# Level scores of a block of linear attention: two 64-row tiles for each pair of heads, fewer columns of K at the three largest levels

## The chip, the cores and the metric

The kernel runs on one core of a Trainium2 chip. The metric is the device time of one execution in microseconds, from the first to the last instruction of that core. Before the change it is 1202.37 us in the median of three runs (1200.03 to 1205.33).

## What is computed

Three layers follow each other. The first is a linear attention with a decay for each channel; batch 4, 8 heads, 768 time steps, 48 channels for each head:

```python
for t in range(S):
    cur = np.einsum('bhd,bhe->bhde', u[None] * kt, vt)
    y[:, :, t] = np.einsum('bhd,bhde->bhe', rt, state + cur)
    state = wt[:, :, :, None] * state + np.einsum('bhd,bhe->bhde', kt, vt)
```

Its output, 3072 tokens of 384 channels, goes through a gated layer (`sigmoid(x @ w_gate) * (x @ w_val) @ w_out`, width 1536) and a second one (`elu(x @ w_in) @ w_out`, width 2048). All is float32.

## The kernel before

**Blocks and units.** Time is cut into NB = 6 blocks of P = 128 steps. The attention of a block is done for two batches at a time, so a block has two halves (`hf`), and this text calls the pair of block and half a unit: there are 12. Within a unit there are G = 8 pairs of heads, four for each of two batches (`b` = 0, 1). A pair of heads stands on 128 partitions, the first head on partitions 0 to 63 (48 used) and the second on 64 to 127 (`e` = 0, 1).

**Levels.** Inside a block the scores between times are built in levels. At level li the 128 times are cut into runs of 2L, L = 2^li; each time in a second half of a run gets its score with each time in the first half of the same run. Between levels R (the queries) of the second halves and K of the first halves are multiplied by products of the decays, so that the next level's product comes out right. R is updated on VectorE (`next_level_r`, L819 to L829), K on GpSimd (`next_level_k`, L450 to L457). Level 0 only updates.

**The stages of a unit**, each with `b` = 0 and then 1: Tw, Tk, Tr (TensorE transposes w, k, r from `nat` into PSUM, ScalarE evacuates), L1 to L6 (score products, L536 to L546), KT (transposes K back), Y (scores times V plus R times the state ST), S (the new state).

**A score step** L1 to L6 does four products, one for each pair of heads: K of the pair, 128 partitions x 128 columns, is loaded as weights, and the second halves of R are streamed, 64 columns of each head, 128 in all. R has two copies of its columns, one for each head, with zeros on the other head's partitions (evacuated by two ScalarE copies of 64 partitions, L685 and L686, zeros from a memset at the start, L950), so that one product gives both heads' scores side by side in one PSUM bank:

```python
Rb = R[:, g].rearrange("q e (i two l) -> q e i two l", two=2, l=L)
last = mm(bank[b][:, p * P:(p + 1) * P].rearrange("p (e i l) -> p e i l", e=2, l=L),
          K[:, g, :], Rb[:, :, :, 1, :], start=True, stop=True)
```

A float32 product is recorded as two weight loads and two matmuls. After a step VectorE updates R for the next level with two instructions, one for each head's partitions (L828), and then, at L1 to L3, copies the scores into A where a mask is set (`copy_predicated`, L853, one instruction for the whole bank). At L4 to L6 ScalarE copies them (L697: 4, 2 and 1 instructions). A has the layout pair, head, time. At L6 the update of R is written to RP, which lies on W and has both heads together, and ScalarE copies the rest of it there (L704), for the product with the state (L565).

**Banks.** Attention has three PSUM banks, used in turn (`attn_bank`, L218): use m goes to bank m mod 3, and TensorE waits in `bank_free` (L496 to L518) until use m - 3 has been read: scores by `d_mask` (VectorE) or `a_score` (ScalarE). The other five banks belong to layer 1.

**Order.** Each engine has a written order. `FIRST` (L84) is block 0 of attention alone, with nothing between its steps. `MIXED` (L79 to L83) puts the 48 steps of the next block's attention between the thirds of layer 1's groups; a third is three products of 512 columns in the program's F32R type (L606, L615), and two thirds, rarely three, lie between two attention steps. MIXED runs once in full for block 1 of attention, where VectorE and ScalarE also split the layer's weights into high and low parts (`split_w1`, L915 and L728), and four times as a loop (L657), for blocks 2 to 5. Then layer 1 of the last block runs alone, and layer 2 follows (L661). VectorE in the mixed blocks also multiplies the gate (L907) and takes the low parts of h (L897).

Of the kernel before, what the change touches and what calls it, by code (L numbers as in the profile page):

```python
# [13 lines left out]
def build(nc, r, k, v, w, u, w_gate, w_val, w_out, w2_in, w2_out, out):  # L14

# [16 lines left out]
    P = 128  # L32
# [19 lines left out]
    assert ATT_BLK % NBK == 0  # L52
# [14 lines left out]
    AT = {use_of(*x): x for x in ORDER}  # L67

# [33 lines left out]
    with ctx:  # L102
# [13 lines left out]
        K = RKW[:, 2 * G * P:3 * G * P].rearrange("p (g t) -> p g t", g=G)  # L116
        W = RKW[:, 3 * G * P:4 * G * P].rearrange("p (g t) -> p g t", g=G)
        KM = K
        RP = W
        A = sb("A", [P, G, 2, P])  # L120
# [23 lines left out]
        masks = sb("masks", [P, NM - 1, P // 2])  # L144
# [26 lines left out]
        a_score, a_rp = sem("a_score"), sem("a_rp")  # L171
# [46 lines left out]
        def attn_bank(hf, name, i):  # L218
            return ATTN + use_of(hf, name, i) % NBK
# [115 lines left out]

# [51 lines left out]
        def _(pool):  # L387
# [7 lines left out]
            for li in range(1, NM):  # L395
                L = 2 ** li
                m = masks[:, li - 1, :].rearrange("p (i l) -> p i l", l=L)
                gp.affine_select(out=m, in_=m, compare_op=ALU.is_ge, fill=0.0, base=0,
                                 pattern=[[-2 * L, P // (2 * L)], [0, L]], channel_multiplier=1).then_inc(p_masks, 1)
            pool.wait_ge(p_masks, NM - 1)  # L400
            for li in range(1, NM):
                L = 2 ** li
                m = masks[:, li - 1, :].rearrange("p (i l) -> p i l", l=L)
                gp.affine_select(out=m, in_=m, compare_op=ALU.is_ge, fill=0.0, base=L - 1,
                                 pattern=[[2 * L, P // (2 * L)], [0, L]], channel_multiplier=-1).then_inc(p_masks, 1)
# [87 lines left out]
        def _(pe):  # L493
            mm = nc.tensor.matmul

            def bank_free(n, hf, name, i):  # L496

                m = use_of(hf, name, i) - NBK
                if m < 0:
                    n, m = n - 1, m + ATT_BLK  # L500
                    if isinstance(n, int) and n < 0:
                        return
                ph, pname, pi = AT[m]
                q = 2 * n + ph
                if pname[0] == "T":
                    pe.wait_ge(a_evac, EVAC * q + 2 * STAGES.index(pname) + pi + 1)
                elif pname == "KT":
                    pe.wait_ge(a_evac, EVAC * q + 6 + pi + 1)
                elif pname[0] == "L" and int(pname[1:]) >= NM:
                    pe.wait_ge(a_score, level(q, int(pname[1:]) - NM, pi, NL - NM))  # L510
                elif pname[0] == "L":
                    pe.wait_ge(d_mask, level(q, int(pname[1:]) - 1, pi, NM - 1))
                elif pname == "Y":
                    pe.wait_ge(d_y, 2 * q + pi + 1)
                elif pname == "S":
                    pe.wait_ge(d_s, 4 * q + 2 * pi + 2)
                else:
                    pe.wait_ge(d_xlo, KC * n + pi + 1)  # L518

            def attention(n, hf, name, b):  # L520
# [15 lines left out]
                elif name[0] == "L":  # L536
# [4 lines left out]
                    bank_free(n, hf, name, b)  # L541
                    for p, g in enumerate(pairs):
                        Rb = R[:, g].rearrange("q e (i two l) -> q e i two l", two=2, l=L)
                        last = mm(bank[b][:, p * P:(p + 1) * P].rearrange("p (e i l) -> p e i l", e=2, l=L),  # L544
                                  K[:, g, :], Rb[:, :, :, 1, :], start=True, stop=True)
                    last.then_inc(s_att, 1)  # L546
                elif name == "Y":
# [3 lines left out]
                    else:  # L551
                        assert AT[use_of(hf, name, 0) - NBK] == (hf, f"L{NL - 1}", 1)
# [114 lines left out]
        def _(act):  # L667
# [3 lines left out]
            def attention(n, hf, name, b):  # L671
                q = 2 * n + hf
                if name[0] == "T" or name == "KT":
# [8 lines left out]
                    if x == 0 and isinstance(n, int) and n == 0 and hf == 0 and b == 0:  # L682
                        act.wait_ge(d_zero, 6)
# [327 lines left out]
```

## Time and profile before

| | us |
|---|---|
| median of three runs | 1202.37 |
| profiled execution, span | 1203.3 |
| TensorE matmuls busy | 1155.1 (96%) |
| TensorE weight loads busy | 1006.2 (84%) |
| VectorE busy | 669.5 (56%) |
| ScalarE busy | 472.2 (39%) |
| GpSimd busy | 295.5 (25%) |

Engines are named PE (matmul), PEld (weight load), DVE (VectorE), ACT (ScalarE), POOL (GpSimd). A tile is given as output<-input with the program's names; RKW holds R, K and W. Matmuls are pipelined and their ends are modelled, so a row's duration is longer than the distance to the next start; that distance is the pace. Attention of block 0 ends near 90.8 us, and the blocks after it end near 224.5, 346.3, 468.1, 590.0 and 711.8 us.

### The profile page before, as it was taken

The page shows a single profiled execution, that of the slowest core. Times are in us where ns is not written, and L with a number is a line of the kernel's source. Part 1 is how long each engine was busy: PE and PEld are TensorE (multiplying, and loading weights), DVE is VectorE, ACT ScalarE, POOL GpSimd, SP SyncE. Part 2 cuts the span into 40 slices and gives each one's busy share as a digit, 9 for nine tenths or more (in the row PEclk, how much of TensorE's full clock was granted, in tenths as well). Part 3 has the DMA queues.
Part 4 walks back from the last instruction along what each step waited for, and adds up shares of the span by engine and source line. Part 5 has one row for each costly group of instructions (what it writes and reads, how often), then busy time and mean ns, then how long its engine had stood idle before and what let it go on. Part 6 is the DMA issues. An engine that isn't in the chain of part 4 may idle for free.

```text
span 1203.3 us, 18133 instructions
## 1 busy us (share of the span) xinstructions
PE 1155.1 (96%) x6336; PEld 1006.2 (84%) x6336; DVE 669.5 (56%) x1044; ACT 472.2 (39%) x889; POOL 295.5 (25%) x290
## 2 busy tenths in 40 slices
PE   5778998999999999999999999999999999999999
PEld 4666777888888888888888888889999899899998
DVE  8777868494839393939393933354433334343433
ACT  2433444333333333333333333365544545454543
POOL 5563434143615351535153520000000000000000
PEclk9879998999999999999999999999999999999999
DMA  5451624122312231133204004220100101010000
GB/s 85 80 95 44 106 65 86 40 37 30 54 40 27 38 48 43 20 45 39 53 12 54 0 19 138 66 71 23 52 0 12 40 0 52 0 52 0 26 0 26
DMA packets 153413, 51.80 MB, mean 43 GB/s; under 512 B 126624, under 2 KB 148768, under 8 KB 153376
## 3 DMA queue, kind: packets, MB, share of 16 engines
q1 hardware_dynamic: 153376, 51.33, 21.0%
q8 instruction: 20, 0.33, 0.1%
q14 instruction: 17, 0.14, 0.0%
HBM read 41.88 MB, written 9.44 MB: 43 GB/s over the span
## 4 chain that ended last, share of the span: by engine, by line
PE 82%; DVE 11%; issue 4%; ACT 2%; DMA 0%; POOL 0%; DVEq 0%; SPq 0%; POOLq 0%; ACTq 0%
PE ps L606 21%; PE ps L639 17%; PE ps L631 16%; PE ps L615 10%; PE ps L544 7%; DVE RKW L828 6%; PE ps L560 3%; PE ps L534 3%; PE ps L565 2%; PE ps L573 2%; DVE hl L897 1%; DVE A L853 1%; DVE WS L917 1%; ACT RKW L669 1%; PE ps L581 1%
## 5 line engine op out<-in xcount | busy, mean ns | idle before, releaser
L606 PE MATMUL ps<-xh,WS 128*128 128x512 f32 x864 | 251.3, 408 | 1.6 <-DVE xl L888 1.6
L669 ACT ACTIVATE hh<-work 128x512 fp32r<-128x512 f32 x168 | 106.4, 633 | 287.5 <-DVE work L907 205.5
L544 PEld LDWEIGHTS ps<-RKW 128*128 128x128 f32 x1152 | 157.2, 203 | 59.1 <-DVE RKW L828 38.8
L544 PE MATMUL ps<-RKW 128*128 128x128 f32 x1152 | 167.6, 293 | 34.2 <-DVE RKW L828 34.0
L639 PE MATMUL ps<-WS,hh 128*128 128x384 f32 x768 | 198.0, 339 | 0.5 <-DVE hl L897 0.5
L828 DVE TENSOR_TENSOR RKW<-RKW,WL 64x256 f32<-64x256 f32 x288 | 186.1, 646 | 16.1 <-PE ps L544 13.7
L606 PEld LDWEIGHTS ps<-xh,WS 128*128 128x128 f32 x864 | 155.1, 190 | 30.7 <-issue 1.8
L897 DVE TENSOR_TENSOR hl<-work,hh 128x512 fp32r<-128x512 f32 x168 | 133.0, 791 | 85.3 <-ACT hh L669 84.3
L631 PE MATMUL ps<-xh,WS 128*128 128x512 f32 x576 | 164.2, 397 | 0.0
L615 PE MATMUL ps<-hh,WS 128*128 128x512 f32 x432 | 161.6, 411 | 0.4 <-DVE hl L897 0.3
L934 DVE SCALAR_TENSOR_TENSOR work<-work,ps 128x512 f32<-128x512 f32 x96 | 66.0, 688 | 172.2 <-ACT work L757 172.2
L456 POOL TENSOR_TENSOR RKW<-RKW,WL 128x256 f32<-128x256 f32 x144 | 111.0, 771 | 189.1 <-PE ps L544 189.1
L639 PEld LDWEIGHTS ps<-WS,hh 128*128 128x128 f32 x768 | 140.8, 188 | 8.7 <-DVE hl L897 1.0
L639 PE MATMUL ps<-WS,hl 128*128 128x384 f32 x384 | 129.9, 338 | 0.0
L606 PE MATMUL ps<-xl,WS 128*128 128x512 f32 x432 | 129.1, 407 | 0.0
L631 PEld LDWEIGHTS ps<-xh,WS 128*128 128x128 f32 x576 | 107.4, 188 | 18.8
L716 ACT ACTIVATE work<-ps 128x512 f32<-128x512 f32 x72 | 43.1, 599 | 155.8 <-PE ps L606 155.0
L755 ACT ACTIVATE work<-ps 128x512 f32<-128x512 f32 x96 | 57.2, 596 | 115.3 <-PE ps L631 115.3
L615 PEld LDWEIGHTS ps<-hh,WS 128*128 128x128 f32 x432 | 81.7, 189 | 17.3 <-DVE hl L897 1.3
L669 ACT ACTIVATE RKW<-ps 128x512 f32<-128x512 f32 (+1 forms) x120 | 70.9, 594 | 53.2 <-PE ps L534 52.8
L669 ACT ACTIVATE A<-ps 16x128 f32<-16x128 f32 (+2 forms) x168 | 57.9, 345 | 82.5 <-PE ps L544 81.0
L907 DVE TENSOR_TENSOR work<-work,ps 128x512 f32<-128x512 f32 x72 | 49.5, 688 | 72.6 <-PE ps L606 48.8
(67 smaller groups left out, 1324.7 us busy)
## 6 DMA issues: line engine op xcount, KB each, us to landing
nat<-in_w_dram SPq DMA_DIRECT2D x24, 192.0 KB, 3.7
nat<-in_k_dram SPq DMA_DIRECT2D x24, 192.0 KB, 4.8
nat<-in_r_dram SPq DMA_DIRECT2D x24, 192.0 KB, 5.2
V<-in_v_dram SPq DMA_DIRECT2D x24, 192.0 KB, 4.5
x_scratch<-work SPq DMA_DIRECT2D x6, 768.0 KB, 3.5
nat<-x_scratch SPq DMA_DIRECT2D x6, 768.0 KB, 5.2
out_dram<-Yt SPq DMA_DIRECT2D x5, 768.0 KB, 3.9
RKW<-in_moe_w_in_dram SPq DMA_DIRECT2D x16, 192.0 KB, 2.4
```

What stands on the lines that cost most here:

```text
L456: gp.tensor_tensor(Kb[:, :, :, 0, :], Kb[:, :, :, 0, :], Wb[:, :, :, 1].to_broadcast([P, PR, P // (2 * L), L]), ALU.mult).then_inc(p_k, 1)
L544: last = mm(bank[b][:, p * P:(p + 1) * P].rearrange("p (e i l) -> p e i l", e=2, l=L), K[:, g, :], Rb[:, :, :, 1, :], start=True, stop=True)
L606: last = mm(ps[:, VAL if val else GATE, :], gate_w(a, val, j, c), xp[b][:, c, :], start=(i == 0 and c == 0), stop=(i == 2 and c == KC - 1))
L615: last = mm(ps[:, ACC + i, :], down_w(a, j, i), hp[b][:, j % 2, :], start=(j == 0 and at == 0), stop=(j == F1 - 1 and at == 2))
L631: last = mm(ps[:, UP2 + j % 4, :], up2_w(a, j, c), xp[b][:, c, :], start=(i == 0 and c == 0), stop=(i == 2 and c == KC - 1))
L639: last = mm(ps[:, ACC2 + b, 0:HD], hp[ap][:, j % 2, b * P:(b + 1) * P], down2_w(wp, j), start=(j == 0 and i == 0), stop=(j == F2 - 1 and i ...
L669: return nc.scalar.activation(o, i, ACT.Copy)
L755: nc.scalar.activation(sig, ps[:, UP2 + j % 4, :], ACT.Relu, scale=-1.0).then_inc(a_relu, 1)
L828: last = tt(out_R, Rb, Wb[rows, :, :, 0].to_broadcast([HP, PR, P // (2 * L), L]), ALU.mult)
L897: tt(hl[:, j % 2, :], h, f32(hh[:, j % 2, :]), ALU.subtract).then_inc(d_lo, 1)
L907: tt(h, sig, ps[:, VAL, :], ALU.mult).then_inc(d_h, 1)
L934: nc.vector.scalar_tensor_tensor(h, sig, -1.0, ps[:, UP2 + j % 4, :], ALU.add, ALU.max).then_inc(d_elu, 1)
```

## The change

R, K and W each hold 128 columns for a pair, R no longer twice and no longer with zeros. A score step does eight products, one for each head, whose operands stand on that head's 64 partitions only; the two heads' scores go to two different PSUM banks, 256 columns in each. At levels 4, 5 and 6 the weights are the first 112, 96 and 96 columns of K. The update of R is one VectorE instruction on 128 partitions, at level 6 in place as well, so RP, its ScalarE copies and their semaphore are gone, and so is the memset of R. A has the layout head, pair, time; the masks are four times as wide; the masked copy and ScalarE's copies read both banks in one instruction, as many instructions as before. A score step takes two places in the turn of the three banks, and `bank_free` waits for both.

```diff
+    SLOTS = []
+    for x in ORDER:
+        SLOTS += [x] * (2 if x[1][0] == "L" else 1)
+    assert len(SLOTS) % NBK == 0
...
-        RKW = sb("RKW", [P, 4 * G * P])
-        R = RKW[:, 0:2 * G * P].rearrange("p (g e t) -> p g e t", g=G, e=2)
+        RKW = sb("RKW", [P, 3 * G * P])
+        R = RKW[:, 0:G * P].rearrange("p (g t) -> p g t", g=G)
...
-        RP = W
-        A = sb("A", [P, G, 2, P])
+        A = sb("A", [P, 2, G, P])
...
         def attn_bank(hf, name, i):
-            return ATTN + use_of(hf, name, i) % NBK
+            return ATTN + SLOTS.index((hf, name, i)) % NBK
+        def head_banks(hf, name, b):
+            at = SLOTS.index((hf, name, b))
+            return sorted((ATTN + at % NBK, ATTN + (at + 1) % NBK))
+        def scores(hf, name, b):
+            lo, hi = head_banks(hf, name, b)
+            return ps[:, lo:hi + 1:hi - lo, 0:PR * P // 2]
...
+            def bank_free(n, hf, name, i):
+                at = SLOTS.index((hf, name, i))
+                last = []
+                for m in range(at, at + (2 if name[0] == "L" else 1)):
+                    last.append(emptied(n if m >= NBK else n - 1, *SLOTS[m - NBK]))
+                if len(last) == 2 and last[0][0] is last[1][0]:
+                    last = last[1:]
+                for s, value in last:
+                    wait(pe, s, value)
...
+                    banks = head_banks(hf, name, b)
+                    used = max(P - L, 3 * P // 4) if li >= NM else P
                     for p, g in enumerate(pairs):
-                        Rb = R[:, g].rearrange("q e (i two l) -> q e i two l", two=2, l=L)
-                        last = mm(bank[b][:, p * P:(p + 1) * P].rearrange("p (e i l) -> p e i l", e=2, l=L),
-                                  K[:, g, :], Rb[:, :, :, 1, :], start=True, stop=True)
+                        for e in range(2):
+                            rows = slice(e * HP, (e + 1) * HP)
+                            Rb = R[rows, g].rearrange("q (i two l) -> q i two l", two=2, l=L)
+                            last = mm(ps[0:used, banks[e], p * HP:(p + 1) * HP].rearrange("p (i l) -> p i l", l=L),
+                                      K[rows, g, 0:used], Rb[:, :, 1, :], start=True, stop=True)
...
-                        copy(R[0:HP, g, 0, :], src[0:HP])
-                        copy(R[HP:P, g, 1, :], src[HP:P]).then_inc(a_evac, 1)
-                    else:
-                        copy((None, K, W, KM)[x][:, g, :], src).then_inc(a_evac, 1)
+                    copy((R, K, W, KM)[x][:, g, :], src).then_inc(a_evac, 1)
...
-                    if li == NL - 1:
-                        act.wait_ge(d_r, level(q, NL - 2, b))
-                        for e in range(2):
-                            rows = slice(e * HP, (e + 1) * HP)
-                            last = copy(RP[rows, b * PR:(b + 1) * PR, 0:L], R[rows, b * PR:(b + 1) * PR, e, 0:L])
-                        last.then_inc(a_rp, 1)
...
-                for e in range(2):
-                    rows = slice(e * HP, (e + 1) * HP)
-                    Rb = blocks(R[rows, pairs, e, :], L)[:, :, :, 1, :]
-                    out_R = blocks(RP[rows, pairs, :], L)[:, :, :, 1, :] if li == NL - 1 else Rb
-                    last = tt(out_R, Rb, Wb[rows, :, :, 0].to_broadcast([HP, PR, P // (2 * L), L]), ALU.mult)
-                last.then_inc(d_r, 1)
+                Rb = blocks(R[:, pairs], L)[:, :, :, 1, :]
+                tt(Rb, Rb, Wb[:, :, :, 0].to_broadcast([P, PR, P // (2 * L), L]), ALU.mult).then_inc(d_r, 1)
```

`emptied` holds the cases of the old `bank_free` (which semaphore and value say that a bank has been read), unchanged.

## Rows read from the trace of the kernel before

**Rows 1.** page, busy time, share of the span and instructions of each engine

```profile
PE 1155.1 (96%) x6336; PEld 1006.2 (84%) x6336; DVE 669.5 (56%) x1044; ACT 472.2 (39%) x889; POOL 295.5 (25%) x290
```

**Rows 2.** busy times by stage: stage, length, engines with (instructions), PEclk, DMA

```profile
0.00:90.80 90.80, 62.09 (x384) 56.55 (x385) 72.20 (x112) 28.49 (x64) 51.95 (x60) 0.87 0.53 87
90.80:224.50 133.70, 122.33 (x705) 102.57 (x705) 100.85 (x158) 52.12 (x112) 49.59 (x46) 0.97 0.36 71
...
346.30:468.10 121.80, 120.68 (x721) 103.93 (x720) 78.06 (x127) 41.41 (x86) 48.50 (x46) 1.00 0.25 39
```

**Rows 3.** TensorE's waits, total, times, longest: 0 to 224.5, then 224.5 to 711.8 us

```profile
PE ps L544 <- DVE RKW L828: 29.5, 25, 4.0
...
PE ps L544 <- DVE RKW L828: 4.5, 12, 0.6
```

**Rows 4.** groups by shape: busy, mean ns; then L828 with min/median/max ns

```profile
L828 DVE TENSOR_TENSOR RKW<-RKW,WL 64x256 f32<-64x256 f32 x288 | 186.1, 646 | 16.1 <-PE ps L544 13.7
L544 PE MATMUL ps<-RKW 128*128 128x128 f32 x1152 | 167.6, 293 | 34.2 <-DVE RKW L828 34.0
...
L897 DVE TENSOR_TENSOR hl<-work,hh 128x512 fp32r<-128x512 f32 x168 | 133.0, 791 | 85.3 <-ACT hh L669 84.3
...
L853 DVE COPY_PREDICATED A<-masks,ps 128x512 f32<-128x512 int32 x72 | 65.8, 915 | 2.3
...
L669 ACT ACTIVATE A<-ps 16x128 f32<-16x128 f32 x96 | 25.7, 268 | 43.9 <-PE ps L544 42.9
...
L828 DVE TENSOR_TENSOR RKW<-RKW,WL x288: 393/423/2056, 17.6 to 692.6; 64x256 f32<-64x256 f32 x144
```

**Rows 5.** timeline of TensorE's weight loads, block 3: start, us, instructions

```profile
400.60 1.99 PEld L560 LDWEIGHTS ps<-V,A 128*128 128x128 f32 x16
402.51 0.97 PEld L565 LDWEIGHTS ps<-ST,RKW 128*128 128x128 f32 x8
403.40 0.77 PEld L606 LDWEIGHTS ps<-xh,WS 128*128 128x128 f32 x4
```

**Rows 6.** timeline of TensorE, block 3, level 1 to level 4

```profile
363.52 1.07 PE L544 MATMUL ps<-RKW 128*128 128x128 f32 x8
...
365.84 1.07 PE L544 MATMUL ps<-RKW 128*128 128x128 f32 x8
...
368.15 1.05 PE L544 MATMUL ps<-RKW 128*128 128x128 f32 x8
...
370.88 1.15 PE L544 MATMUL ps<-RKW 128*128 128x128 f32 x8 [0.27 <-DVE RKW L828]
...
378.54 1.15 PE L544 MATMUL ps<-RKW 128*128 128x128 f32 x8
```

**Rows 7.** timeline of VectorE, the same stretch

```profile
366.31 1.32 DVE L853 COPY_PREDICATED A<-masks,ps 128x512 f32<-128x512 int32 x1
...
368.35 2.40 DVE L828 TENSOR_TENSOR RKW<-RKW,WL 64x256 f32<-64x256 f32 x2
370.78 1.31 DVE L853 COPY_PREDICATED A<-masks,ps 128x512 f32<-128x512 int32 x1
```

**Rows 8.** timeline of TensorE, block 1, first and last score step of a half

```profile
106.94 1.18 PE L544 MATMUL ps<-RKW 128*128 128x128 f32 x8 [0.28 <-DVE RKW L828]
...
138.80 1.16 PE L544 MATMUL ps<-RKW 128*128 128x128 f32 x8 [0.36 <-DVE RKW L828]
```

**Rows 9.** timeline of the opening, score steps of TensorE; last row VectorE

```profile
15.50 4.68 PE L544 MATMUL ps<-RKW 128*128 128x128 f32 x24 [1.98 <-DVE RKW L828]
...
27.00 6.64 PE L544 MATMUL ps<-RKW 128*128 128x128 f32 x32 [1.58 <-DVE RKW L828]
...
38.72 1.16 PE L544 MATMUL ps<-RKW 128*128 128x128 f32 x8 [1.21 <-DVE RKW L828]
...
39.91 1.18 DVE L828 TENSOR_TENSOR RKW<-RKW,WL 64x256 f32<-64x256 f32 x2 [0.37 <-PE ps L544]
```

**Rows 10.** a 512-column product of layer 1, min/median/max ns

```profile
L606 PE MATMUL ps<-xh,WS x864: 388/394/774, 94.1 to 788.8; 128*128 128x512 f32 x173
```

More of the change, by code:

```diff
@@ L51, in build @@
     NBK = 3
-    assert ATT_BLK % NBK == 0
     EVAC = 8
@@ L66, in build @@
             [(0, "XT", i) for i in range(KC)]
-    AT = {use_of(*x): x for x in ORDER}
+    SLOTS = []
+    for x in ORDER:
+        SLOTS += [x] * (2 if x[1][0] == "L" else 1)
+    assert len(SLOTS) % NBK == 0
     GROUPS = []
@@ L143, in build @@
         hl = sb("hl", [P, 2, TOK], F32R)
-        masks = sb("masks", [P, NM - 1, P // 2])
+        masks = sb("masks", [P, NM - 1, PR * P // 2])
         ident = sb("ident", [P, P])
@@ L396, in _ @@
                 L = 2 ** li
-                m = masks[:, li - 1, :].rearrange("p (i l) -> p i l", l=L)
+                m = masks[:, li - 1, :].rearrange("p (g i l) -> p g i l", g=PR, l=L)
                 gp.affine_select(out=m, in_=m, compare_op=ALU.is_ge, fill=0.0, base=0,
-                                 pattern=[[-2 * L, P // (2 * L)], [0, L]], channel_multiplier=1).then_inc(p_masks, 1)
+                                 pattern=[[0, PR], [-2 * L, P // (2 * L)], [0, L]], channel_multiplier=1).then_inc(p_masks, 1)
             pool.wait_ge(p_masks, NM - 1)
@@ L402, in _ @@
                 L = 2 ** li
-                m = masks[:, li - 1, :].rearrange("p (i l) -> p i l", l=L)
+                m = masks[:, li - 1, :].rearrange("p (g i l) -> p g i l", g=PR, l=L)
                 gp.affine_select(out=m, in_=m, compare_op=ALU.is_ge, fill=0.0, base=L - 1,
-                                 pattern=[[2 * L, P // (2 * L)], [0, L]], channel_multiplier=-1).then_inc(p_masks, 1)
+                                 pattern=[[0, PR], [2 * L, P // (2 * L)], [0, L]], channel_multiplier=-1).then_inc(p_masks, 1)
             gp.memset(ST[:], 0.0).then_inc(p_zero, 1)
@@ L494, in _, with emptied @@
             mm = nc.tensor.matmul
[L496 to L503, printed above, removed]
+            def emptied(n, ph, pname, pi):
                 q = 2 * n + ph
                 if pname[0] == "T":
[L506 to L516, printed above, removed]
-                else:
-                    pe.wait_ge(d_xlo, KC * n + pi + 1)
+                    return a_evac, EVAC * q + 2 * STAGES.index(pname) + pi + 1
+                if pname == "KT":
+                    return a_evac, EVAC * q + 6 + pi + 1
+                if pname[0] == "L" and int(pname[1:]) >= NM:
+                    return a_score, level(q, int(pname[1:]) - NM, pi, NL - NM)
+                if pname[0] == "L":
+                    return d_mask, level(q, int(pname[1:]) - 1, pi, NM - 1)
+                if pname == "Y":
+                    return d_y, 2 * q + pi + 1
+                if pname == "S":
+                    return d_s, 4 * q + 2 * pi + 2
+                return d_xlo, KC * n + pi + 1
+            def bank_free(n, hf, name, i):
[7 more added lines that the diff above has]
+                    wait(pe, s, value)
             def attention(n, hf, name, b):
@@ L853, in attention @@
                         nc.vector.copy_predicated(
-                            blocks(A[:, pairs].rearrange("p g e t -> p (g e) t"), L)[:, :, :, 1, :],
-                            masks[:, li - 1, :].bitcast(I32).rearrange("p (i l) -> p i l", l=L).unsqueeze(1)
-                            .to_broadcast([P, 2 * PR, P // (2 * L), L]),
-                            bank[b].rearrange("p (x i l) -> p x i l", x=2 * PR, l=L)).then_inc(d_mask, 1)
+                            A[:, :, pairs].rearrange("p e g (i two l) -> p e (g i) two l", two=2, l=L)[:, :, :, 1, :],
+                            masks[:, li - 1, :].bitcast(I32).rearrange("p (x l) -> p x l", l=L).unsqueeze(1)
+                            .to_broadcast([P, 2, PR * P // (2 * L), L]),
+                            scores(hf, name, b).rearrange("p e (x l) -> p e x l", l=L)).then_inc(d_mask, 1)
                     if name == "L4" and b == 0:
```

27 lines of the change are left out of this document (10 added, 17 removed).

## The prediction

> **What bounds the kernel now.** I read the page's busy times first, then the busy times by stage. TensorE is busy 96% of the span [rows 1], and the stages tell where it isn't: in the opening (block 0 of attention alone, 0 to 90.8 us) it is busy 62 of 91 us at a granted clock of 0.87, in the first mixed block 122 of 134 us, in each of the four loop blocks 120.7 of 121.8 us [rows 2]; layer 2, which follows, has no attention in it. The waits say who holds TensorE up: VectorE's update of R (L828), 29.5 us before 224.5 us and 4.5 us in the four loop blocks together [rows 3]. So what happens to VectorE is worth something in the first 224 us, at most 12 us of it in block 1 (133.7 against 121.8 us for the same work), while in 487 us of loop blocks each nanosecond of TensorE's own queue is a nanosecond of the end.
>
> **What a score step costs TensorE.** A step has 4 products that are recorded as 8 loads and 8 matmuls (1152 matmuls over 144 steps) [rows 4]. What paces such a stream is the load of 128 columns: 16 pairs with 48 moving columns go by in 1.91 us (119 ns each), 8 pairs with 96 moving columns in 0.89 us (111 ns each) [rows 5], so the moving width doesn't show. A step is thus 8 x 0.111 = 0.89 us, and with the two thirds of a layer-1 group that follow it a slot of the loop takes 2.32 us (363.52 to 365.84) [rows 6].
>
> **Part 1, two 64-row tiles in place of one 128-row product.** The step now has 16 loads and 16 matmuls with 64 moving columns each. No instruction of the trace uses half of the rows, so the price is bounded: if the loads of the two halves run beside each other, the step stays at 8 x 0.111 = 0.89 us; if they go one after the other, it is 16 x 0.111 = 1.78 us. Below 0.89 it can't fall, since each half still loads 8 times. I take 0.89: the nearest rows show that a load already runs wholly beside a matmul [rows 5], and the two halves share neither rows nor a PSUM bank. That is my weakest step.
>
> **Part 2, 112, 96 and 96 columns at levels 4, 5 and 6.** No row has a load of another width. Above, it brings nothing; below, it scales with the columns: 0.89 x 16/128 = 0.11 us and 0.89 x 32/128 = 0.22 us twice, 0.55 us for each half-unit, 1.1 us for a unit (one of the 12 pairs of block and half). I take the scaling, because 128 columns in 111 ns is the only thing that sets the rows 5 pace: 9 us over the eight units of the loop. The Trainium skill, page "TensorE: Matmul & The Clock Gate", section "LDWEIGHTS (loading the stationary operand)", says the same of the width and adds that the number of rows makes no difference; by that alone 16 loads would cost double unless they overlap, which no row here can show.
>
> **Part 3, VectorE's update in one instruction.** The 336 halves of an update (288 of them in the row, the other 48 are level 0) become 168 instructions on all 128 partitions; the 64-row ones have 256 elements in each partition and so will these. The instruction takes 0.42 us in the median and 0.646 in the mean, with single ones up to 2 us [rows 4]. Each block has 56, so 28 x 0.65 = 18 us of VectorE's time go, out of 101 us busy in block 1 [rows 2, 4]. The copies into RP and the second half of the R evacuation go too; ScalarE is 39% busy [rows 1], and they are put down as nothing.
>
> **Part 4, the banks, the wait that is added.** Each score step takes two of three banks. Its two slots are those of three slots before, and one of them is the first bank of the step just before. So TensorE can't begin a score step until VectorE's masked copy (L1 to L3) or ScalarE's copies (L4 to L6) of the previous step are done; before, it looked two steps further back. Behind the waiting product stand the layer-1 products, which have no part in it. Today TensorE is well ahead: level 1's second step starts at 365.84, while the previous tile is read from 366.31 to 367.63; level 2's first starts at 368.15, while the tile before is read until 372.09 [rows 6, 7]. That lead goes. But VectorE is late there only because it works off a backlog of L828 pairs (2.40 us for one step's pair, [rows 7]), and these halve. So I rebuild the slot as a ring: product group with its load uncovered 1.15 or 1.16, update 0.42, masked copy 1.31 at level 1 or 0.72 (the mean of L853, 0.915, is one 1.31 and two 0.72), and handovers of 0.13 from VectorE's end to TensorE (370.75 to 370.88), 0.03 between VectorE's own and 0.13 back, together 0.3 [rows 4, 6, 7]. Level 1: 3.19 us, levels 2 and 3: 2.60 us. From the first step of level 1 to the first of level 4: 2 x 3.19 + 4 x 2.60 = 16.8 us. Today it is 378.54 - 363.52 = 15.0 us [rows 6]. The added wait thus costs 1.8 us a unit if VectorE's layer-1 work falls beside the product group, 0.6 if every handover is as short as the 0.03 between VectorE's own, and up to 3 us where that work gets in between; I take 1.8. At levels 4 to 6 ScalarE's copies (4 x 0.27 us) [rows 4] start at once and fit beside the 1.4 us of layer-1 products; 0.2 us for places where ScalarE is late. Against that, what VectorE holds up at levels 4 to 6 goes, 0.4 us.
>
> **The sum**, against the profiled span of 1203.3 us (the median of the runs is 1202.4, so 0.9 less):
> - Loop, eight units: -1.1 (loads) + 1.8 + 0.2 - 0.4 = +0.5 us each, +4 us. Ends: -7 and +14.
> - Block 1: its twelve steps take 31.9 us from first to last start (106.94 to 138.80) against 11 slots of 2.32, 25.5 us, where TensorE sets the pace [rows 6, 8]. VectorE loses 18 us of work, the ring takes some back: I take -8 of the 12 us that it is longer than a loop block. Ends: -12 and -2.
> - Opening, two units with nothing between the steps: today 24.4 us from 15.50 to 39.88 [rows 9]. Handovers are shorter there (39.88 to 39.91 from TensorE to VectorE), so I take the ring with 0.1: 2 x 2.99 + 4 x 2.40 = 15.6 to level 4, and then six steps of 1.16 + 0.1 and ScalarE's copies of at most 4 x 0.27, 2.0 each, 12 us: 27.6 us, +3.2, less 0.4 (one update at level 0), some +2.5 a unit. If TensorE idles more and its clock falls to 1.2 GHz, groups take twice as long, as 32 matmuls in 6.64 us show beside 8 in 1.16 [rows 9]: up to +5 more a unit. I take +5 for both. Ends: 0 and +14.
> - Layer 2 and the tail: 0. Two memsets and wider masks at the start run beside the first loads of r: 0.
>
> Together +4 - 8 + 5 = +1: 1204 us of span, **1203 us** at the median. All ends on one side would be -19 and +26; they are independent, so its own range is 1189 to 1219.
>
> **The rivals.**
> *A. Going between 128-row and 64-row products costs TensorE twice a step.* Then a load isn't pulled ahead across the change. A 512-column product takes 0.394 us to its end, while one follows the other every (2.32 - 0.89) / 6 = 0.24 us, and a load that nothing covers costs 0.1 more (a group of 1.15 against one of 1.05) [rows 6, 10]: in, 0.394 - 0.24 + 0.1 = 0.25 us; out, from the 1.05 - 7 x 0.111 = 0.27 us of a score matmul, as much at most. Where TensorE waits for the bank anyway (5 of 12 steps) the way in is free, so 7 x 0.5 + 5 x 0.25, some 5 us a unit: 41 in the loop, some 5 in block 1, 1 in the opening: **1250 us**. Against it: nothing in this trace shows TensorE emptying between two kinds of product. The same figure stands for tiles that overlap in part, 0.4 us a step. The Trainium skill, "TensorEngine Tiling (Array Packing)", section "Key Properties", states that changing the tiling mode drains TensorE. No row here can show it.
> *B. The loads of the two halves go one after the other.* 16 x 0.111 at levels 1 to 3, +0.89 a step; 1.56 and 1.34 at the others, +0.67 and +0.45. A unit: 6 x 0.89 + 2 x (0.67 + 0.45 + 0.45) = 8.5 us, and the gain of part 2 is in it already, so 9.6 us above the forecast: 8 x 9.6 + about 3 x 9 (one of the other four units is covered by VectorE's work in block 1) = 104: **1307 us**. Against it: the halves share no row. For it: nothing in the trace loads two at once.
> *C. The ring is longer.* The update costs its mean 0.65 in place of 0.42, and every third step meets a layer-1 operation of 0.79 us [rows 4]: every step +0.23 and +0.26, 2.9 us on 16.8 in six steps, so +4.7 a unit where I took 1.8. Times twelve, +35: **1238 us**. This is the case that makes it slower with no fault of TensorE, and it decides from about 2 us a unit, where the gains of parts 2 and 3 are used up.
>
> **How the numbers follow.** Forecast 0.55, A 0.22, B 0.12, C 0.11. 0.5% is 6 us, about what a measurement of this kernel tells from no change. The forecast's own range reaches past it on both sides: of its 0.55, 0.24 is faster, 0.18 the same, 0.13 slower. Of C 0.02 is the same. Faster 0.24, same 0.20, slower 0.56. The range leaves out B and a little on both sides: 1187 to 1260.
>
> **What would show it.** L544's successor with 2304 matmuls; in the loop a slot of levels 4 to 6 under 2.29 us says that the halves overlap and width pays, 2.8 says A, 3.1 says B. A longer gap on both sides of a group, with the group itself at 0.9, is A. In the waits, TensorE held by L853 in place of L828 is the ring, some 12 us in the loop if I am right, over 30 if C. VectorE's L828: 168 instructions of 0.42 to 0.65. Block 1 near 126 us and the opening near 96. What makes the prediction wrong most easily is part 1.

## The result and the profile after

The changed kernel takes 1253.7 us (median of four runs, 1253.5 to 1259.0) against 1202.3 us before: a ratio of 1.043, 95% interval 1.041 to 1.046. It is slower by 51 us. Lines move: the score product is L548 (before L544), the update of R L814 (L828), the masked copy L838 (L853), layer 1's products L609 and L618 (L606, L615). The page's busy times and granted clock of the kernel after, which answer to [rows 1]:

```profile
PE 1196.3 (96%) x7488; PEld 1012.2 (81%) x7488; DVE 531.0 (42%) x875; ACT 440.8 (35%) x817; POOL 301.6 (24%) x290
...
PEclk9956899999999999999999999999999999999999
```

VectorE lost 138 us of work and TensorE, as busy in share as before, gained 41 us. The two profiled executions differ by 48.8 us, and the stages below are theirs. Next the busy times by stage (length; busy us and instructions of PE, PEld, DVE, ACT, POOL; granted clock; DMA), for the opening, block 1 and one loop block, as in [rows 2]. Below them, the lengths of the stages from the starts of their first products in both traces:

```profile
0.00:117.30 117.30, 76.54 (x577) 70.44 (x578) 46.88 (x83) 22.97 (x52) 56.70 (x60) 0.78 0.43 69
117.30:250.60 133.30, 127.11 (x897) 102.23 (x896) 81.45 (x129) 46.61 (x100) 48.15 (x46) 0.96 0.35 69
377.30:505.10 127.80, 126.51 (x915) 102.22 (x914) 54.58 (x99) 36.30 (x74) 49.18 (x46) 1.00 0.24 38
```

| stage | before | after | difference |
|---|---|---|---|
| opening | 90.8 | 117.3 | +26.5 |
| block 1 | 133.6 | 133.3 | -0.3 |
| loop, four blocks | 487.3 | 510.0 | +22.7 |
| the rest | 491.5 | 491.5 | 0 |

So there are two losses of about the same size, and nothing gained. That block 1 stands even is in part the work of a low clock (below). The waits of TensorE (for what, us in total, times, longest) tell that they are of different kinds; up to 250.6 us, then from there to the end of the loop ([rows 3]):

```profile
PE ps L548 <- DVE A L838: 20.9, 16, 2.0
PE ps L548 <- ACT A L672: 7.5, 7, 1.4
...
PE ps L548 <- DVE RKW L814: 4.8, 2, 3.5
PE ps L548 <- POOL RKW L452: 4.0, 4, 1.0
...
PE ps L548 <- DVE A L838: 2.9, 12, 0.3
PE ps L609 <- issue: 2.1, 3, 0.8
```

In the opening TensorE stands and waits for whoever empties its bank. In the loop it waits 2.9 us in all for a bank, stands 2.1 us more in three places, one in each turn of the loop from the second on, some 6 us into it ("issue", no engine named; the loop before shows none), and needs 22.7 us more: there its own queue got longer. The groups by shape, which answer to [rows 4]:

```profile
L548 PE MATMUL ps<-RKW 64*128 64x64 f32 x1152 | 92.2, 306 | 26.2 <-DVE A L838 21.4 <-DVE RKW L814 4.8
...
L814 DVE TENSOR_TENSOR RKW<-RKW,WL 128x256 f32<-128x256 f32 x144 | 67.1, 466 | 167.4 <-PE ps L548 167.3
L838 DVE COPY_PREDICATED A<-masks,ps 128x512 f32<-128x512 int32 x72 | 65.1, 904 | 0.0
L548 PE MATMUL ps<-RKW 64*96 64x64 f32 x768 | 48.2, 271 | 8.4 <-ACT A L672 4.4 <-POOL RKW L452 4.0
```

An update is one instruction of 0.47 us where there were two of 0.65; the masked copy costs what it did.

**The loop.** Timeline of TensorE in block 3 (start, length, instructions), two steps of level 5, then its weight loads at the first of them. The second block has a step of level 5 of the kernel before, in the same way.

```profile
416.65 0.40 PE L609 MATMUL ps<-xl,WS 128*128 128x512 f32 x1
416.98 0.90 PE L548 MATMUL ps<-RKW 64*96 64x64 f32 x16
417.81 0.97 PE L609 MATMUL ps<-xh,WS 128*128 128x512 f32 x3
...
419.41 0.90 PE L548 MATMUL ps<-RKW 64*96 64x64 f32 x16
...
416.98 0.76 PEld L548 LDWEIGHTS ps<-RKW 64*96 64x96 f32 x16 [0.36 <-issue]
417.81 0.53 PEld L609 LDWEIGHTS ps<-xh,WS 128*128 128x128 f32 x3
```

```profile
385.27 0.40 PE L615 MATMUL ps<-hh,WS 128*128 128x512 f32 x1
385.51 1.05 PE L544 MATMUL ps<-RKW 128*128 128x128 f32 x8
386.32 0.48 PE L615 MATMUL ps<-hh,WS 128*128 128x512 f32 x1
...
385.28 1.10 PEld L544 LDWEIGHTS ps<-RKW 128*128 128x128 f32 x8
386.29 0.19 PEld L615 LDWEIGHTS ps<-hh,WS 128*128 128x128 f32 x1
```

Two things are to be seen. The sixteen products of a step do take no longer than the eight before (0.90 against 1.05 us to the end): they start in pairs 5 to 7 ns apart, one from each half of the rows, a pair every 85 ns. And the score step no longer begins under cover. Before, its first load starts 0.01 us after the last 512-column product does (385.27, 385.28), its first product 0.24 after. Now load and product both start 0.33 us after it (416.65, 416.98). On the way out, unrounded starts give 0.174 us from the last score product to the next layer-1 load, where it was 0.002; before, layer 1's first product followed 0.03 us behind the last score product, now 0.20. A step pays 0.09 going in and 0.17 coming out. The slots, from one step's start to the next one's in the timelines, measure it whole; the table has those with six 512-column products in them where nothing holds TensorE up before the change. With 128 loaded columns (levels 2 and 3) the step costs 0.35 more than the 2.29 of before, or 0.32 more than the 2.32 of level 1, so some 0.06 is in the group itself:

| slot after a step of | before, not held up | after | steps in a block |
|---|---|---|---|
| level 1 | 2.32 | 2.95 | 4 |
| levels 2 and 3 | 2.29 | 2.64 | 8 |
| level 4 | 2.29 | 2.53 | 4 |
| levels 5 and 6 | 2.29 | 2.43 | 8 |

Not every slot lost as much. Before the change VectorE's updates stretched most slots of levels 2 and 3, to as much as 3.10 us; after it they are 2.64 throughout. Slot for slot, the 22 within the halves of a loop block grew by 4.7 us together. The last step of each half and what follows it add 0.2, and the stretch before a block's first score step 0.1 in the first turn and 0.9 to 1.1 in the other three, where the 2.1 us of "issue" lie. That makes the 4.9 to 6.0 us by which the blocks are longer (5.7 in the mean).

**The opening.** Timeline of TensorE, half 0, and of VectorE at the first step ([rows 9]; the time in brackets is the idle time before, and its releaser):

```profile
14.71 1.97 PE L548 MATMUL ps<-RKW 64*128 64x64 f32 x16 [1.30 <-DVE RKW L814]
18.50 1.97 PE L548 MATMUL ps<-RKW 64*128 64x64 f32 x16 [1.82 <-DVE A L838]
...
35.05 1.76 PE L548 MATMUL ps<-RKW 64*112 64x64 f32 x16 [1.22 <-DVE A L838]
38.16 1.76 PE L548 MATMUL ps<-RKW 64*112 64x64 f32 x16 [1.36 <-ACT A L672]
...
48.74 1.55 PE L548 MATMUL ps<-RKW 64*96 64x64 f32 x16 [0.83 <-ACT A L672]
...
16.73 0.43 DVE L814 TENSOR_TENSOR RKW<-RKW,WL 128x256 f32<-128x256 f32 x1 [1.23 <-PE ps L548]
17.07 1.28 DVE L838 COPY_PREDICATED A<-masks,ps 128x512 f32<-128x512 int32 x1
```

This is the ring in the open: product group, update, masked copy, next group, with TensorE and VectorE never busy together. And a group takes 1.97 us where the loop's takes 1.11: it goes at the pace of the 1.2 GHz level. For this half the granted clock has to be read with care: the trace of the changed kernel has no clock entry before 52.4 us, and the page counts such time as 1.00. In the second half it has entries, 0.50 from 66.0 to 117.2 us, and the groups have the same pace:

```profile
83.29 1.97 PE L548 MATMUL ps<-RKW 64*128 64x64 f32 x16 [1.21 <-DVE A L838]
...
75.00:90.00 15.00, 8.79 (x77) 8.00 (x76) 5.87 (x11) 1.60 (x5) 6.21 (x6) 0.50 0.04 13
```

So I go by the pace where there is no entry. Twelve steps need 35.6 us (14.71 to 50.29) where they needed 24.4 [rows 9].

**Block 1.** It is as long as before (133.3 against 133.6 us), and this too has to do with the clock. From 137.7 to 147.9 us, right after TensorE waited 1.95 us for the masked copy, the granted clock is 0.50:

```profile
137.70:147.90 10.20, 10.19 (x50) 7.89 (x52) 4.12 (x7) 1.01 (x2) 3.82 (x4) 0.50 0.10 30
```

Two kernels further down have the same block 1 and differ only in block 0. There the clock stays at 1.00 in block 1, and it takes 129.0 and 129.1 us. The first of them:

```profile
129.90:258.90 129.00, 122.57 (x896) 98.80 (x895) 81.47 (x129) 46.50 (x100) 48.14 (x46) 1.00 0.35 72
```

So the low clock costs this block some 4.3 us. Before the change it was low there for 6.8 us, at a price that no run shows.

### The profile page after: what moved, and what is told of

It reads as the page before. It is cut to its first block, busy times and chain, and to the rows that moved or that the text cites. A ratio compares the mean times of both kernels' runs of the same rounds, so it can differ in the third digit from the quotient of the medians.

```text
span 1252.1 us, 20147 instructions
## 1 busy us (share of the span) xinstructions
PE 1196.3 (96%) x7488; PEld 1012.2 (81%) x7488; DVE 531.0 (42%) x875; ACT 440.8 (35%) x817; POOL 301.6 (24%) x290
## 4 chain that ended last, share of the span: by engine, by line
PE 88%; issue 4%; DVE 3%; POOL 2%; ACT 1%; DMA 0%; DVEq 0%; POOLq 0%; SPq 0%; ACTq 0%
PE ps L609 24%; PE ps L642 16%; PE ps L634 16%; PE ps L618 11%; PE ps L548 10%; PE ps L564 4%; PE ps L534 3%; PE ps L568 2%; PE ps L576 2%; DVE A L838 2%; POOL RKW L452 2%; PE ps L584 1%; DVE work L892 0%; DMA nat<-in_w_dram 0%; ACT hh L672 0%
## 5 line engine op out<-in xcount | busy, mean ns | idle before, releaser
L609 PE MATMUL ps<-xh,WS 128*128 128x512 f32 x864 | 253.3, 410 | 3.7 <-issue 2.1
L548 PEld LDWEIGHTS ps<-RKW 64*128 64x128 f32 (+2 forms) x2304 | 147.2, 200 | 90.3 <-issue 35.5
L548 PE MATMUL ps<-RKW 64*128 64x64 f32 (+2 forms) x2304 | 167.5, 291 | 40.4 <-DVE A L838 23.8
L609 PEld LDWEIGHTS ps<-xh,WS 128*128 128x128 f32 x864 | 154.9, 190 | 37.6 <-issue 5.2
L452 POOL TENSOR_TENSOR RKW<-RKW,WL 128x256 f32<-128x256 f32 x144 | 123.3, 856 | 222.4 <-PE ps L548 222.0
L618 PE MATMUL ps<-hh,WS 128*128 128x512 f32 x432 | 162.2, 413 | 0.4 <-DVE hl L882 0.3
L882 DVE TENSOR_TENSOR hl<-work,hh 128x512 fp32r<-128x512 f32 x168 | 123.7, 737 | 85.0 <-ACT hh L672 84.2
L814 DVE TENSOR_TENSOR RKW<-RKW,WL 128x256 f32<-128x256 f32 x144 | 67.1, 466 | 167.4 <-PE ps L548 167.3
L609 PE MATMUL ps<-xl,WS 128*128 128x512 f32 x432 | 130.5, 410 | 0.0
L642 PE MATMUL ps<-WS,hl 128*128 128x384 f32 x384 | 129.9, 338 | 0.0
L618 PEld LDWEIGHTS ps<-hh,WS 128*128 128x128 f32 x432 | 81.2, 188 | 20.0 <-DVE hl L882 1.3
L609 PEld LDWEIGHTS ps<-xl,WS 128*128 128x128 f32 x432 | 77.2, 190 | 16.1
L618 PE MATMUL ps<-hl,WS 128*128 128x512 f32 x216 | 85.3, 395 | 0.0
```

Source lines behind the costliest of these rows:

```text
L452: gp.tensor_tensor(Kb[:, :, :, 0, :], Kb[:, :, :, 0, :], Wb[:, :, :, 1].to_broadcast([P, PR, P // (2 * L), L]), ALU.mult).then_inc(p_k, 1)
L548: last = mm(ps[0:used, banks[e], p * HP:(p + 1) * HP].rearrange("p (i l) -> p i l", l=L), K[rows, g, 0:used], Rb[:, :, 1, :], start=True, ...
L609: last = mm(ps[:, VAL if val else GATE, :], gate_w(a, val, j, c), xp[b][:, c, :], start=(i == 0 and c == 0), stop=(i == 2 and c == KC - 1))
L618: last = mm(ps[:, ACC + i, :], down_w(a, j, i), hp[b][:, j % 2, :], start=(j == 0 and at == 0), stop=(j == F1 - 1 and at == 2))
L642: last = mm(ps[:, ACC2 + b, 0:HD], hp[ap][:, j % 2, b * P:(b + 1) * P], down2_w(wp, j), start=(j == 0 and i == 0), stop=(j == F2 - 1 and i ...
L814: tt(Rb, Rb, Wb[:, :, :, 0].to_broadcast([P, PR, P // (2 * L), L]), ALU.mult).then_inc(d_r, 1)
```

## The experiments

The theory after the comparison: the loop's loss is the change between 128-row and 64-row products, the opening's is the ring together with the low clock. The rivals: the ring costs in the loop too; the opening is slow for the clock alone. Line numbers shift by a few in each kernel.

### The widths alone, in the kernel before

```diff
+ used = max(P - L, 3 * P // 4) if li >= NM else P
- last = mm(bank[b][:, p * P:(p + 1) * P]..., K[:, g, :], ...)
+ last = mm(bank[b][0:used, p * P:(p + 1) * P]..., K[:, g, 0:used], ...)
```

> The kernel before with one edit: at levels 4, 5 and 6 the 128-row product loads the first 112, 96 and 96 columns of K (one bank for a step, R doubled with zeros, two updates, as before). Theory W (a load costs by its columns, also over 128 rows): 0.11 us less for each step of level 4 and 0.22 us for each of levels 5 and 6, 1.1 us for each of 12 units, most of it on the path: 1189 to 1192 us, and in the loop a slot of level 5 falls from 2.29 to 2.08 us. Rival (the load has a fixed price, or only 64-row tiles gain by it): 1202 us and a slot of 2.29.

Measured: 1203.1 us, ratio 0.999 (0.997 to 1.001). The shapes show it:

```profile
L545 PEld LDWEIGHTS ps<-RKW 128*96 128x96 f32 x384 | 47.2, 166 | 17.3 <-DVE RKW L829 13.0
```

The load is shorter (166 ns in the mean against 205 for 128 columns in the same trace), but pairs of load and product go by in 108 to 110 ns, where 128 columns took 112, and a slot of level 5 in the loop is 2.27 us and not the 2.08 expected. With 128 moving columns something else, most likely the product itself, needs nearly as long as the load. Part 2 brings nothing alone.

### The same in the changed kernel: all levels at full width

```diff
- used = max(P - L, 3 * P // 4) if li >= NM else P
+ used = P
```

> The changed kernel with all 128 columns of K at every level. Theory W: levels 4 to 6 pay 0.11, 0.22 and 0.22 us a step back, 1.1 us a unit, more in the opening where the clock is low: 1267 to 1272 us, and slots of level 5 in the loop 2.64 in place of 2.43 us. Rival (columns cost nothing in a 64-row tile, the slot is set by something else): 1254 us.

Measured: 1269.4 us, ratio 1.053 (1.049 to 1.058), 15.7 us above the changed kernel. Its loop blocks are 2.0 us longer, 1.0 a unit; the opening, at the low clock, is 10.5 us longer, and block 1 is 2.3 us shorter, because its clock stays at 1.00. With 64 moving columns the load does set the pace, and the width is worth what part 2 said of it (1.1).

### The banks alone, in the kernel before

Each score step of the kernel before takes two places in the order of the banks and waits for both to be read, but writes only one of them.

```diff
- AT = {use_of(*x): x for x in ORDER}
+ SLOTS = []
+ for x in ORDER:
+     SLOTS += [x] * (2 if x[1][0] == "L" else 1)
...
- return ATTN + use_of(hf, name, i) % NBK
+ return ATTN + SLOTS.index((hf, name, i)) % NBK
```

> The kernel before with one edit: a score step still writes one bank, but takes two places in the turn of the banks, so TensorE waits as in the changed kernel; products, updates and copies are as before. Theory R (the wait for the step before makes a ring of TensorE, VectorE and back): the ring is longer here than in the changed kernel, since the update is still two instructions of 0.42 to 0.65 us. Level 1: 1.15 + 0.3 + 0.85 to 1.3 + 1.31 = 3.6 to 4.1 us, levels 2 and 3: 3.0 to 3.5; some 20 us against 15.0 from level 1 to level 4, +5 a unit, and the opening with a clock that falls near 120 us: 1265 to 1285 us. Rival (the banks are innocent and the whole loss of the changed kernel is in its 64-row products): 1202 us.

Measured: 1309.8 us, ratio 1.084 (1.078 to 1.089): the added wait alone costs 107 us. In its waits and in its opening:

```profile
PE ps L550 <- DVE A L859: 90.3, 71, 3.4
...
29.40 2.05 PE L550 MATMUL ps<-RKW 128*128 128x128 f32 x8 [2.13 <-DVE A L859]
```

Masked copies hold TensorE up 71 times, a loop block is 13.7 us longer and the opening 44.5. In the loop a slot of level 1 is 4.0 us and one of levels 2 and 3 is 3.4, as the ring with two updates was expected to give (3.6 to 4.1 and 3.0 to 3.5). The changed kernel pays much less for the same wait. I put that down to its update, one instruction and not two, so that part 3 is what makes the ring bearable; no run has the ring and the single update with 128-row products, so this is argued and not shown.

### The ring taken out of the changed kernel's opening

Layer 1 doesn't run in the opening, so its four banks are free there. The steps of block 0 take banks 0 and 1, or 2 and 3, and so wait for the step before the last and not for the last one.

```diff
  def head_banks(hf, name, b, n=None):
+     if isinstance(n, int) and n == 0:
+         return [0, 1] if b == 0 else [2, 3]
...
+ if isinstance(n, int) and n == 0 and name[0] == "L":
+     if name != "L1":
+         wait(pe, *emptied(n, hf, f"L{int(name[1:]) - 1}", i))
...
+     return
```

> The changed kernel, but in block 0 the score steps use the four banks of layer 1 that stand empty then, one pair for each batch, so that a step waits only for the step two before it (the same batch, one level down), as it does before the change. Everything after block 0 is as in the changed kernel. Theory R (in the opening the wait for the step just before is what costs): products and the VectorE work of the other batch overlap again, the ring of two steps is 1.97 to 2.1 us a step even at the low clock, 24 steps fall from 3.0 to about 2.1 us: opening 117 to 95 us, 1231 us. If the clock rises as well, up to 10 us less. Rival (the low clock or the 64-row products themselves make it long): the opening stays above 110 us and the time above 1247 us.

Measured: 1228.1 us, ratio 1.020 (1.017 to 1.023). The opening is 93.4 us, 23.8 shorter, and the rest is as in the changed kernel. Timeline of TensorE:

```profile
14.67 7.49 PE L556 MATMUL ps<-RKW 64*128 64x64 f32 x64 [1.34 <-DVE RKW L822]
22.39 7.90 PE L556 MATMUL ps<-RKW 64*128 64x64 f32 x76 [0.23 <-DVE A L846]
```

64 products in 7.49 us are 0.117 us each, the low pace still; in the second half, where the trace has clock entries, the granted clock is 0.50. So the opening loses its time to the ring; the low clock alone, with the groups beside VectorE's work again, leaves 2.6 us. In the ring each slow group lies end to end with VectorE, so the low clock is paid for only there. Of the 51 us this leaves 25: the loop's 23 and 2.6 in the opening.

### What the clock has to do with it

Four kernels add products to block 0 that keep TensorE at work behind each score step. They compute nothing that is used. The first adds eight small ones of 64 rows, the others one 512-column product of 128 rows: to the changed kernel, to the kernel before, and to the kernel with the banks alone.

```diff
  last.then_inc(s_att, 1)
+ if isinstance(n, int) and n == 0:
+     for x in range(8):
+         rows = slice(x % 2 * HP, (x % 2 + 1) * HP)
+         mm(ps[:, (GATE, VAL)[x % 2], 0:HP], ident[rows, :], ident[rows, 0:HP], ...)
```

```diff
  last.then_inc(s_att, 1)
+ if isinstance(n, int) and n == 0:
+     mm(ps[:, GATE, :]..., ident[:], ident[:].unsqueeze(1).to_broadcast([P, 4, P]), ...)
```

> The changed kernel with eight small 64-row products (identity by 64 columns of it, to two banks of layer 1 that nobody uses yet) behind each score step of block 0, where TensorE stands idle for 1 to 2 us a step. They compute nothing. Theory C (the opening is long because TensorE idles and its clock is then granted at 1.2 GHz): the granted clock of the opening returns to about 1.0, its groups from 1.97 to 1.11 us, and the opening from 117 to about 98 us: 1235 us. Rival (the ring alone makes the opening long, the clock is only a sign of it): the opening stays at 117 us or grows by the products' own time, 1254 us or more.

> The changed kernel with one product of 128 rows and 512 columns (identity by itself, to a bank of layer 1 not yet in use) behind each score step of block 0, in place of the eight small ones of the run before, which left the clock at 1.2 GHz with TensorE busy throughout. Theory C2 (the small products don't keep the clock up, wide ones do): granted clock near 1.0, groups of 1.1 us in place of 1.97, the opening from 117 to 98 to 105 us, 1235 to 1242 us. Rival (nothing in the opening raises it, or the added product's own 0.85 us takes back what the clock gives): 117 us of opening or more, 1254 us or more.

> The kernel before with the same 512-column product behind each score step of block 0, where its granted clock was 0.87. If the clock is what it lacks: groups of 2.09 us at the low clock become 1.16, some six of 24, part of them hidden behind VectorE: 2 to 5 us less, 1198 us. If the added product gets in the way of the score steps (TensorE is busy 62 of 91 us there): 1203 to 1215 us.

> The kernel before with two places in the turn of the banks for a score step (128-row products, the ring; opening 135 us at a clock of 0.6) and the 512-column product behind each score step of block 0. Theory P (64-row products are what keeps the clock low, as it stayed low with TensorE busy throughout in the changed kernel with the same added products): here the clock returns to about 1.0, groups from 2.05 to 1.15 us, the opening from 135 to 115 us, 1290 us. Rival (the ring's pattern keeps it low whatever the rows): groups stay at 2.05 us and the opening at 135 us or more, 1309 us or more.

Measured: 1263.0, 1258.8, 1204.1 and 1284.4 us, ratios 1.047 (1.043 to 1.051), 1.046 (1.041 to 1.051), 1.001 (0.999 to 1.003) and 1.068 (1.066 to 1.070). The openings: 129.9, 127.8, 91.0 and 110.1 us. Timelines of TensorE at the same place, in this order:

```profile
28.27 1.94 PE L548 MATMUL ps<-RKW 64*128 64x64 f32 x16
29.98 1.94 PE L554 MATMUL ps<-ident 64*128 64x64 f32 x16
```

```profile
28.21 2.07 PE L552 MATMUL ps<-ident 128*128 128x512 f32 x2
30.21 1.97 PE L548 MATMUL ps<-RKW 64*128 64x64 f32 x16
```

```profile
29.64 1.05 PE L544 MATMUL ps<-RKW 128*128 128x128 f32 x8
30.53 1.02 PE L548 MATMUL ps<-ident 128*128 128x512 f32 x2
```

```profile
20.36 2.05 PE L550 MATMUL ps<-RKW 128*128 128x128 f32 x8 [1.09 <-DVE A L862]
...
28.49 1.13 PE L550 MATMUL ps<-RKW 128*128 128x128 f32 x8 [1.28 <-DVE A L862]
```

In the first two TensorE is busy for 29.0 and 30.0 of the 30 us from 15 to 45, and it stays at 1.94 to 2.07 us a group, the pace of 1.2 GHz. The granted clock says the same where the trace has entries, in the first from 30 to 45 us, in the second from 90 to 105:

```profile
30.00:45.00 15.00, 15.00 (x155) 15.00 (x153) 5.31 (x10) 2.89 (x10) 4.35 (x5) 0.50 0.17 30
...
90.00:105.00 15.00, 15.00 (x73) 8.71 (x72) 5.61 (x10) 2.67 (x9) 4.78 (x5) 0.50 0.10 27
```

In the other two, whose score products have 128 rows, the groups of the last fall from 2.05 to 1.13, and those of the third are at 1.05. In the last one TensorE even idles between the groups. So idle time alone doesn't account for the low clock in these openings; what differs is the 64-row products. Why is open. The last kernel also separates the costs: the banks alone cost 44.5 us in the opening at the low clock, and 19.3 with the clock back at 1.00 from 24.5 us on, but for 65.5 to 75.7 us. The third kernel, without the ring, gains nothing: its clock is low for 10 us of the opening, the kernel before's for some 24 after its first entry, and both openings take 91 us. The filler's own time is in that too, so it is no clean price of the clock.

### The price of a change of rows

One small product (K by 8 columns of R) is put into the middle of every score step of the changed kernel, once with 64 rows like its neighbours, once with 128. Both write a part of the bank that nobody reads, and only the second adds a change of rows, there and back.

```diff
  for p, g in enumerate(pairs):
+     if p == 2:
+         some = slice(0, HP)      # the second kernel: slice(0, P)
+         mm(ps[:, banks[0], 3 * P:3 * P + 8], K[some, g, :], R[some, g, 0:8], ...)
```

> The changed kernel with one small 64-row product more in the middle of each score step (K of one head by 8 columns of R, to columns of the step's first bank that nobody reads). It computes nothing that is used, and it is the control for the next run. Two loads of 128 columns in the same row group, one of which may run beside the other half's: 0.11 to 0.22 us a step, 144 steps, twice that in the opening: 1270 to 1290 us.

> The same product, at the same place, but over all 128 rows: two changes of the row tiling more in each step. Theory S (a load isn't pulled ahead across a change of the tiling, in or out; the changed kernel's slots of level 5 and 6 show 0.35 us for the two changes of a step): 0.3 to 0.4 us a step above the 64-row control in the loop, more at the opening's low clock, so 45 to 65 us above the control in all. Rival (the slot is longer for another reason, such as the wait for the bank; changes of the tiling are free): as the control, within 10 us.

Measured: 1290.3 and 1325.2 us, ratios 1.073 (1.066 to 1.079) and 1.102 (1.095 to 1.108). A slot of levels 2 and 3 in the loop, in the one and in the other:

```profile
432.44 0.66 PE L551 MATMUL ps<-RKW 64*128 64x64 f32 x8
...
435.29 0.61 PE L551 MATMUL ps<-RKW 64*112 64x64 f32 x8
```

```profile
451.33 0.66 PE L551 MATMUL ps<-RKW 64*128 64x64 f32 x8
451.92 0.39 PE L547 MATMUL ps<-RKW 128*128 128x8 f32 x2
452.24 0.66 PE L551 MATMUL ps<-RKW 64*128 64x64 f32 x8
...
454.42 0.61 PE L551 MATMUL ps<-RKW 64*112 64x64 f32 x8
```

2.85 us and 3.09 us. The loop blocks differ by 6.07 us, 0.25 for each of 24 changes there and back. The 64 rows more are all that differs. One could suspect that the control's product hides behind the other half's and the 128-row one can't. But the control already pays 0.21 us a step (2.85 against 2.64), about two loads at 0.111, and the 0.25 comes on top. That is the loop's mechanism by itself, and it costs TensorE time; it is less than the 0.32 to 0.35 of the real one, which lies between a score step and 512-column products. The whole run is 35 us longer, where 45 to 65 were expected; the sign and place are as expected, the size is not.

## Why the prediction was right in part

It held that the outcome was more likely slower than not (0.56), and its range holds 1253.7. Its likeliest case, no change at 1203, did not come. That rival A's 1250 is so near is luck: two misses cancel. With its terms added to the forecast's own, it gave the loop +45, block 1 -3 and the opening +6 where +22.7, -0.3 and +26.5 were measured. Its mechanism is there, its price was too high, and most of the opening's loss is another mechanism.

- **Part 1, 0.89 us a step, is the step that failed**, though not in what it feared most. The halves do run beside each other, as it assumed: sixteen products in eight pairs 5 to 7 ns apart, 0.90 us to the end at level 5 (1.11 us at levels 1 to 3). Rival B is out. The Trainium skill, "TensorE: Matmul & The Clock Gate", section "Part 3: Packing small matmuls", has tiles of different rows start about 4 ns apart; the trace agrees with 5 to 7. What the step put at nothing is the way in and out, rival A's mechanism, 0.32 to 0.35 us a step in the loop where A had 0.5. The sign named for A, a longer gap on both sides of a group of 0.9, is what the trace shows. The Trainium skill, "TensorEngine Tiling (Array Packing)", section "Key Properties", states that changing the mode drains TensorE. The trace agrees as far as it can show it: the load starts 0.33 us after the start of the last product of the other kind and not 0.01. Rival A had been given 0.22 because no row of before could show it. With A's price of 0.5 it was nearer than with 0.
- **Part 2** is right in size (1.0 a unit for 1.1) and wrong in its reason. The load of 128 columns isn't the only thing that sets the pace of [rows 5]: the kernel before with narrower loads gains nothing. With 64-row products of 64 moving columns the gain is there; that it is the halved moving width that brings it is argued, since the rows changed too.
- **Part 3** is right: 67.1 us for 144 updates, 0.47 each (0.42 to 0.65 forecast). VectorE has 19 us less to do in block 1, 18 forecast. But block 1, which should have gained 8, gained 0.3. Some 4.3 us of that is the stretch at granted clock 0.50, which the forecast didn't have: where the clock stays up, the same block takes 129.0 us and gains 4.6. Against the rest stand the changes of its 24 steps, by the loop's 0.32 some 7.7 us, an estimate; no run separated them there.
- **Part 4, in the loop**: six steps from level 1 to level 4 were to take 16.8 us and take 16.5 and 16.8 (395.45 to 411.92; 454.77 to 471.61). The number is right and the mechanism only in part. At level 1 the ring sets the slot (2.95, forecast 3.19). At levels 2 and 3, forecast at 2.60 by the ring, the slot of 2.64 is TensorE's own, 2.29 + 0.35. Hence TensorE is held by the masked copy for 2.9 us and not 12. Rival C, a longer ring, is out in the loop as well.
- **The opening** was given +5, at most +14, and cost 26.5. That the clock could fall was seen, and the ring had +3.2 a unit at full clock. The term for it, "up to +5 more a unit", is mis-sized: twelve groups, each on the path, that take 1.97, 1.76 or 1.55 in place of 1.16 are 6 x 0.81 + 2 x 0.60 + 4 x 0.39 = 7.6 us. 3.2 + 7.6 = 10.8, and 11.2 were measured, so the ring's own term holds. Besides, the +5 taken for both units is twice the ring's own +2.5, so the clock was in the sum at nothing, as something that might happen, and even the end of +14 didn't hold it. In the second unit the twelve steps need 35.7 us where they needed 25.8. The other 5 us or so of the 26.5 lie outside the score steps.
- **Layer 2 and the tail** at nothing is right (491.5 us in both).

What would have told beforehand: the bounds of an operation the trace doesn't show have to include what happens at its edges, not only its own time, and twelve such edges a unit were known.

## What to carry to other kernels

Products over half of the rows do run two at a time, but where they are woven in small groups between full products, each group pays its way in and out; count those edges before you split a product. A second PSUM bank for each step, out of three, cut the distance at which producer and consumer may run from three steps to one, and where nothing else fills TensorE that distance was the whole lead; look there for idle banks first, as the run at 1228.1 us did. A narrower load is not a gain by itself: here it brought 1.0 us a unit beside 64 moving columns and nothing beside 128.

## What the runs showed of the hardware

- Going from 512-column products over 128 rows to products over 64 rows and back costs TensorE 0.32 to 0.35 us (slots of 2.64 against 2.32 and 2.29 at the same 128 loaded columns), and 0.25 us between short products.
- With 64-row products TensorE kept the pace of 1.2 GHz through the opening's score steps, even where filler kept it busy (1.94 us for 16 products that take 1.11 in the loop; granted clock 0.50 from 30 to 45 us with TensorE busy for all 15). With the wide filler beside 128-row products the granted clock rose to 1.00 at 19.9 and 24.5 us, after first groups near 15 us, and beside 64-row ones it didn't. In the loop, where 128-row products of layer 1 have most of the time, it is 1.00 with the 64-row products in between; in block 1 it is, but for 10.2 us.
- The granted clock of the page can be 1.00 for want of an entry. In the changed kernel with the wide filler it stands at 1.00 from 15 to 45 us, while a 512-column product takes 2.07 us for two instructions, which take 1.02 at full clock. The trace has no clock entry there before 62.2 us. From 75.9 to 120.3 us it has 0.50, and the same product takes the same 2.07 us. So the pace was right; that the missing entries stand for a low clock is inferred from this. The busy times of the stretch without entries, columns as above:

```profile
15.00:45.00 30.00, 30.00 (x144) 17.43 (x142) 10.52 (x19) 2.15 (x8) 10.96 (x11) 1.00 0.08 16
```

- f32 products of 128 columns on both sides go by in 112 ns a pair of load and product, with 96 loaded columns in 108 to 110, and pairs of 64-row products with 96 loaded and 64 moving columns in 85.
